# An attention and feed-forward kernel: attend behind the scores, one PSUM bank for the up blocks, and eleven w_in pieces split in the first six pairs

**Profile.** How to read it: one execution, slowest core, us unless ns; L and a number is a source line. 1 busy time by engine, 2 the same in 40 slices (tenths; PEclk the granted TensorE clock), 3 DMA queues, 4 the chain that set the end, 5 groups by cost and what they waited for, 6 DMA issues and landing times.

```text
span 1261.1 us, 18119 instructions
## 1 busy us (share of the span) xinstructions
PE 1231.7 (98%) x6240; PEld 993.3 (79%) x6240; DVE 704.4 (56%) x1434; ACT 564.0 (45%) x1164; POOL 617.8 (49%) x687
## 2 busy tenths in 40 slices
PE   5789999999999999999999999999999999999998
PEld 3667777777777777777888888888888888888887
DVE  6478777777777767777778942323223323222222
ACT  4656667666666666666533322222222222222221
POOL 4767565665655666655534433333333333333332
PEclk9889999999999999999999999999999999999999
DMA  4533234333433333342136541131131131321211
GB/s 122 158 104 87 78 112 131 91 90 102 132 107 92 122 91 103 98 144 81 34 111 206 141 139 51 51 116 43 51 117 50 47 112 50 105 64 46 80 50 59
DMA packets 150949, 118.80 MB, mean 94 GB/s; under 512 B 63680, under 2 KB 115008, under 8 KB 150848
## 3 DMA queue, kind: packets, MB, share of 16 engines
q1 hardware_dynamic: 150848, 117.55, 31.6%
HBM read 96.54 MB, written 20.97 MB: 93 GB/s over the span
## 4 chain that ended last, share of the span: by engine, by line
PE 94%; DVE 2%; POOL 2%; ACT 1%; issue 1%; DMA 0%; DVEq 0%; SPq 0%; POOLq 0%; ACTq 0%
PE psum L555 15%; PE psum L556 14%; PE psum L557 14%; PE psum L574 7%; PE psum L581 7%; PE psum L576 7%; PE psum L580 7%; PE psum L579 7%; PE psum L575 7%; PE psum L646 3%; PE psum L610 3%; PE psum L631 2%; PE psum L591 1%; POOL probs L486 1%; ACT probs L766 1%
## 5 line engine op out<-in xcount | busy, mean ns | idle before, releaser
L471 POOL TENSOR_SCALAR w_out_hi<-w_out_raw 128x512 fp32r<-128x512 f32 x192 | 138.9, 724 | 581.5 <-PE psum L581 312.5
L555 PE MATMUL psum<-x_parts,w_in_hi 128*128 128x512 f32 x768 | 308.3, 401 | 0.0
L556 PE MATMUL psum<-x_parts,w_in_hi 128*128 128x512 f32 x768 | 300.4, 391 | 0.0
L557 PE MATMUL psum<-x_parts,w_in_lo 128*128 128x512 f32 x768 | 300.2, 391 | 0.0
L473 POOL TENSOR_TENSOR w_out_lo<-w_out_raw,w_out_hi 128x512 fp32r<-128x512 f32 x192 | 261.9, 1364 | 16.0
L1012 DVE TENSOR_TENSOR g_lo<-act_a,g_hi 128x512 fp32r<-128x512 f32 x192 | 139.7, 728 | 184.9 <-ACT g_hi L807 181.6
L797 ACT ACTIVATE hs<-psum 128x512 f32<-128x512 f32 x96 | 57.4, 598 | 359.9 <-PE psum L557 359.9
L555 PEld LDWEIGHTS psum<-x_parts,w_in_hi 128*128 128x128 f32 x768 | 144.7, 188 | 34.6 <-issue 6.7
L557 PEld LDWEIGHTS psum<-x_parts,w_in_lo 128*128 128x128 f32 x768 | 144.6, 188 | 31.3
L556 PEld LDWEIGHTS psum<-x_parts,w_in_hi 128*128 128x128 f32 x768 | 145.0, 189 | 27.7
L574 PE MATMUL psum<-g_hi,w_out_hi 128*128 128x512 f32 x384 | 157.6, 411 | 1.5 <-issue 1.5
(11 more groups left out here) (76 smaller groups left out, 1641.3 us busy)
## 6 DMA issues: line engine op xcount, KB each, us to landing
w_out_raw<-in_moe_w_out_dram SPq DMA_DIRECT2D x192, 256.0 KB, 2.7
vals<-in_v_dram SPq DMA_DIRECT2D x80, 112.0 KB
w_stage<-in_moe_w_in_dram SPq DMA_DIRECT2D x32, 256.0 KB, 2.9
w_dram<-w_stage SPq DMA_DIRECT2D x16, 512.0 KB, 3.1
raw<-in_k_dram SPq DMA_DIRECT2D x96, 64.0 KB, 2.5
raw<-in_q_dram SPq DMA_DIRECT2D x96, 64.0 KB, 2.2
y_dram<-y_stage SPq DMA_DIRECT2D x24, 256.0 KB, 3.5
x_raw<-y_dram SPq DMA_DIRECT2D x6, 1024.0 KB, 5.1
```

The source lines that it names most:

```text
L555: pe.matmul(to, hi, x[:, 0, c], start=(c == 0), stop=False)
L556: pe.matmul(to, hi, x[:, 1, c], start=False, stop=False)
L557: last = pe.matmul(to, lo, x[:, 0, c], start=False, stop=(c == KC - 1))
```

**Old kernel.**

| | us |
|---|---|
| median of 3 runs (1262.34 to 1263.8) | 1262.38 |
| the profiled execution | 1262.92 |
| its span, first to last instruction | 1261.1 |
| TensorE busy | 1231.7 |
| VectorE / GpSimd / ScalarE busy | 704.4 / 617.8 / 564.0 |
| mean granted TensorE clock | 0.993 |

**Reference program.**

```python
scores = scale * q @ k.T                     # q, k, v: 4 batches, 8 heads, 768 rows, 64
keep   = is_global | is_local                # first 8 keys, and the last 96 positions
scores = where(keep, scores + bias, -1e9)    # bias falls with the distance, per head
a      = exp(scores - max(scores)); a = a / (sum(a) + 1e-9)
x      = a @ v                               # as 3072 tokens x 512
h = x @ w_in;   y   = (h * cos(h)) @ w_out   # layer 1, d_ff 2048
h = relu(y @ w_in2); out = (h * h) @ w_out2  # layer 2, d_ff 2048
```

**Change tried.**

- Attention on TensorE: in pair p, `attend` of group p+9 stands directly behind the scores of group p+11, where attend of p+10 stood at the pair's end. ScalarE's `round_x` moves behind the first `front`, VectorE's `low_x` behind `reduces`.
- Banks: all up blocks from step 2 on use bank 4, and `up(F)` for F >= 3 waits until the block before it has been copied. Bank 5 is now for the transposes of q and k (groups from 12 on) and the output of attend; 6 and 7 for scores and turned probabilities alone. `transpose_qk` waits for `low_x` of the group three before instead of for `reduces`; `scores` waits for the copies of the turned probabilities.
- w_in: the lead splits pieces 0 to 4 (`EARLY = 5`), the pairs 0 to 5 split the other eleven, one ahead of and one behind each pair's other GpSimd work; SP's loads move with them. `W2_FROM` is 6.

```diff
-        T_BANK, GEN_BANK = 6, 7
+        GEN_BANK, GEN_T_BANK = 7, 6
         def out_bank(G):
-            return 7 if G < AHEAD - 1 else 6
+            return 7 if G < AHEAD - 1 else 5
+
+        def turn_bank(G):
+            return 6 if G <= AHEAD else 5
         def hidden_bank(F):
-            return 2 + F if F < 2 else 4 + F % 2
+            return 2 + F if F < 2 else 4
-        W2_FROM = 4
+        W2_FROM = 6
+        EARLY = 5
# SyncE
-                        if G < 10:
+                        if G < EARLY + 1:
                             load_w_in(G + 1)
...
-                load_w_in(11)
                 load_w_out(2)
-                load_w_in(12)
                 load_w_out(3)
                 for p in range(L1_PAIRS):
                     pair(p, True)
-                    if p < 2:
-                        load_w_in(13 + 2 * p)
-                        if p == 0:
-                            load_w_in(14)
+                    for m in (EARLY + 2 + 2 * p, EARLY + 3 + 2 * p):
+                        if m < FC:
+                            load_w_in(m)
# GpSimd
-                    split_in(G)
+                    if G < EARLY:
+                        split_in(G)
...
-                    if p < 3:
-                        split_in(AHEAD + 2 * p)
+                    if EARLY + 2 * p < FC:
+                        split_in(EARLY + 2 * p)
                     pair(p, True)
-                    if p < 2:
-                        split_in(AHEAD + 2 * p + 1)
+                    if EARLY + 2 * p + 1 < FC:
+                        split_in(EARLY + 2 * p + 1)
# TensorE: up, transpose_qk, scores, turn_probs, pair
-                if F >= 4:
-                    pe.wait_ge(h_copied, F - 1)
+                if F >= 3:
+                    pe.wait_ge(h_copied, F)
...
                 if G > AHEAD:
-                    pe.wait_ge(scores_biased, 4 * (G - 1) + 2)
+                    pe.wait_ge(x_lo_ready, G - 2)
...
-                if G >= AHEAD:
+                if G == AHEAD:
                     pe.wait_ge(x_lo_ready, G - 1)
+                if G > AHEAD:
+                    for s in probsT_copied:
+                        pe.wait_ge(s, G - 1)
...
-                    pe.wait_ge(qkT_copied, min(G + 3, GROUPS))
                     pe.wait_ge(scores_biased, 4 * min(G + 2, GROUPS))
...
                     scores(G)
+                if window and 0 < p and G - 2 < GROUPS:
+                    attend(G - 2)
                 down(F, window)
...
                 down(F + 1, window)
-                if window and G - 1 < GROUPS:
-                    attend(G - 1)
# ScalarE, pair
+                if F + 3 < STEPS_ALL:
+                    front(F + 3)
                 if window and p > 0 and G - 2 < GROUPS:
                     round_x(G - 2)
-                if F + 3 < STEPS_ALL:
-                    front(F + 3)
# VectorE, pair
-                if window and p > 0 and G - 2 < GROUPS:
-                    low_x(G - 2)
                 if F + 2 < STEPS:
                     angle(F + 2)
                 if window and G < GROUPS:
                     reduces(G)
+                if window and p > 0 and G - 2 < GROUPS:
+                    low_x(G - 2)
```

More of the change, by code:

```diff
@@ L588, in transpose_qk @@
                 if G > AHEAD:
-                    pe.wait_ge(scores_biased, 4 * (G - 1) + 2)
+                    pe.wait_ge(x_lo_ready, G - 2)
                 for n in range(4):
-                    last = pe.transpose(psum[:, T_BANK, P * n:P * n + P], raw[:, G % 3, n // 2, n % 2], ident[:])
+                    last = pe.transpose(psum[:, turn_bank(G), P * n:P * n + P], raw[:, G % 3, n // 2, n % 2], ident[:])
                 last.then_inc(qk_transposed, 1)
@@ L617, in turn_probs @@
                 if G >= AHEAD - 1:
-                    pe.wait_ge(qkT_copied, min(G + 3, GROUPS))
                     pe.wait_ge(scores_biased, 4 * min(G + 2, GROUPS))
                 if G == GROUPS - 1:
-                    pe.wait_ge(x_lo_ready, G)
+                    for s in probsT_copied:
+                        pe.wait_ge(s, G)
                 for h in range(2):
@@ L700, in each @@
                             i, t = divmod(4 * r + n, T)
-                            last = pe.transpose(psum[:, T_BANK, P * n:P * n + P], gen_raw[:, i, t], ident[:])
+                            last = pe.transpose(psum[:, GEN_T_BANK, P * n:P * n + P], gen_raw[:, i, t], ident[:])
                         last.then_inc(gen_transposed, 1)
@@ L753, in copy_qk @@
                 ends = kq[:, j, BACK:Q_AT + 2 * P].rearrange("p (a n) -> p a n", a=2)[:, :, GLOB:]
-                last = act.copy(ends, psum[:, T_BANK].rearrange("p (a n) -> p a n", a=2))
+                last = act.copy(ends, psum[:, turn_bank(G)].rearrange("p (a n) -> p a n", a=2))
                 if r == 0:
                     last = act.copy(kq[:, j].rearrange("p (a n) -> p a n", a=2)[:, :, 0:GLOB],
-                                    psum[:, T_BANK, None, 0:GLOB].to_broadcast((P, 2, GLOB)))
+                                    psum[:, turn_bank(G), None, 0:GLOB].to_broadcast((P, 2, GLOB)))
                 last.then_inc(qkT_copied, 1)
@@ L1102, in each @@
                         dve.wait_ge(gen_transposed, 3 * (PAIRS * b + j) + r + 1)
-                        dve.tensor_copy(gen_qkT[:, 4 * P * r:4 * P * (r + 1)], psum[:, T_BANK]).then_inc(gen_qkT_copied, 1)
+                        dve.tensor_copy(gen_qkT[:, 4 * P * r:4 * P * (r + 1)], psum[:, GEN_T_BANK]).then_inc(gen_qkT_copied, 1)
                 def unit(b, j, h, t, n):
```

**Outcome.** New time over old: 0.9887, so faster.

| | before | changed |
|---|---|---|
| median, us | 1262.7 | 1248.2 (4 runs, 1246.7 to 1251.2) |
| profiled execution, us | 1262.92 | 1248.4 |
| its span, us | 1261.1 | 1246.6 |
| ratio, with 95% interval | | 0.9887 (0.9867 to 0.9906) |
| first up block starts at, us | 63.88 | 60.62 |

The changed kernel is 1.1% faster. 1248.6 was forecast.

What follows compares the result with a forecast made beforehand. TensorE, 98% busy, bounds the kernel; gains must come from its idle time, half clock or own work. Savings of 3.3 + 3.3 + 7.2 = 13.8 us give 1248.6 us; range 1240.5 to 1257, 8 in 10.

Steps and rivals of the forecast that it cites:

- Splits leave the lead: Lead, before the first up block: w_in splits taken off GpSimd's chain of waits save 3.3 us, between 1.5 and 4.5.
- Pair 0 and pair 1: First two pairs: transposes stop waiting for VectorE's reduces, new waits take part back; 3.3 us saved, between 1.3 and 4.4.
- The wait ahead of up(3): Ahead of pair 0: up(3) waits 0.8 us for front(2), covered by the 1.51 us wait ahead of down(0).
- Attend behind the scores: Pairs 1 to 36 on TensorE: one entry and one restart saved, 0.20 us a pair, 7.2 us, between 3.2 and 14.4.
- (a): Joint of scores and attend: saves only its lower bound, 4 us less gained, 1252.6 us; chance 0.13.
- (b): Joint of scores and attend: needs no gap of its own, 0.40 us saved a pair, 1241.4 us; chance 0.12.
- One bank: Steady pairs: up blocks wait for ScalarE's copy out of the single bank, 1.5 us of cover left, cost 0.
- Rival (d): Steady pairs: single bank binds in every pair, VectorE beside GpSimd splits the likely cause; slower, 1278 us; chance 0.07.
- Pieces in pairs 0 to 5, W2_FROM, SyncE's queue: Moved w_in splits and loads cost nothing, under 2.5 us of cover a pair on GpSimd.
- Rival (c): Early waits only change places: clock falls in pair 0's two new waits, lead gains 1.5 us; 1252.4 us; chance 0.13.

**Why the prediction was right, point by point.**

- **Splits leave the lead: 3.3 forecast, 3.3 in the trace, 4.2 by the median of the part alone.** That the trace gives just 3.3 is luck: other traces with the same lead give 3.0 to 4.9, the upper end beyond the stated 4.5. The hand walk had the attend of group 7 2.9 us sooner; it started at 55.78 instead of 59.01, 3.2 us. What was next late came as said, and more of it: the chain of waits of the changed kernel from 36 to 58 us is led by the q load:

```profile
43.89 0.47 SPq L274
44.37 0.04 issue
44.41 2.20 DMA raw<-in_q_dram
...
48.41 2.81 DMA raw<-in_q_dram
...
52.55 1.89 ACT probs L771 x8
...
55.78 1.97 PE psum L651 x16
```

  The mechanism was told too narrowly: I counted a w_in load in SyncE's queue as 0.9 us on one group. The order on GpSimd, which was my whole chain, gives 2.4 of the 4.2 us; the other 1.8 I put down to the loads. The chain of the kernel before with move_tail moved shows them on the way, but no run takes the loads alone away. The clock gave nothing at the attend of group 7 (1.97 us, half clock again).
- **Pair 0 and pair 1: 3.3 forecast, 2.8 measured.** The walk was right in each step: a wait of 1.4 ahead of turn_probs (1.38), of 2.3 ahead of up(5) (1.88), the clock did not fall. The wait ahead of up(3) was covered, as said: down(0)'s wait shrank from 1.51 to 0.5 us. But the cause was incomplete. I put the gain to the banks; with the banks alone and attend in its old place it is nil by the medians (a new wait of 2.84 us and half clock behind it take it back). And only 0.9 us of the gain is idle time, the rest hangs on the clock. The prediction said so ("2 us of it are gone" if it falls), and it fell in one of the six traces with these two waits, the one with move_tail moved, which cost 1.4 us. That it stayed up in the profiled run is in part luck.
- **Attend behind the scores: 7.2 forecast, 8.4 measured.** The joint costs what scores to down cost, 0.29 us, as taken. The term was mis-sized by 0.03 us a pair in the mean. The entry and the restart are 0.20; in the pair shown the rest is in the up block behind a down, whose twelve matmuls start within 2.49 us (204.91 to 207.40) against 2.63 before (199.31 to 201.94), 0.14 instead of the 0.11 of one restart:

```profile
201.94 0.39 PE L557 MATMUL psum<-x_parts,w_in_lo 128*128 128x512 f32 x1
```
  In the twelve pairs with the 128-row attend it is 0.27 in all; I had read only a pair of the other kind, and why these save more stays open. Rivals (a) and (b) fall with this: neither a restart nor a free joint.
- **One bank: cost 0 forecast, 0 measured**, and the point from which it costs was placed at 1.5 us; the runs place it between 1.1 and 2.3, in keeping with the 1.0 to 1.6 us of cover. The forecast 1.5 us was the upper part of that range. Rival (d) exists beyond it and not here. Its named cause did appear: VectorE is busy 26 us longer than with attend in its old place, and in the pair shown above its first angle step takes 1.50 us while GpSimd splits, and 0.41 for the next step F, with GpSimd idle. It was absorbed:

```profile
205.00 1.50 DVE L997 TENSOR_SCALAR turns<-hs 128x512 f32<-128x512 f32 x1
...
211.21 0.41 DVE L997 TENSOR_SCALAR turns<-hs 128x512 f32<-128x512 f32 x1
```
- **Pieces in pairs 0 to 5, W2_FROM, SyncE's queue: nothing forecast, nothing found.** No matmul waits for w_in_lo in any of the traces; one weight load did, 0.2 us, with attend at the pair's end.
- Rival (c), the early waits that only change places with a fall of the clock, did not come in the changed kernel's trace; it did in those of the kernel with attend at the pair's end and of the changed kernel with move_tail moved.

The profiled run was forecast at 1249.1 and took 1248.4 us. Behind this small error stand 1.2 us more from the joints and 0.5 us less in the first pairs, which cancel in part; the terms were good to 20% in this one trace, and the half clock moves the first two by more than that.

**What to carry to other kernels.**

Small matmuls of other tile forms cost more at their borders than inside: put them together. Price a border from the distances between the starts of the matmuls on its two sides (here 0.09 us over the pace at the entry, 0.11 to 0.14 at the restart); the load engine's gap tells which block it belongs to. Before a buffer is made single, list for every use the distance between the release and the next need in the trace before; above the smallest distance the cost begins at once and in every round. When taking work off a chain helps, change its place in the order and its loads separately as well: two bounds that lie close together hide each other, and moving either alone shows little. And read a term of 1 to 2 us from more than one trace before you call it confirmed.

**What was not expected of the hardware.**

- The 0.29 and 0.17 us gaps of the weight loads do not depend on what follows: the same behind scores before a full-width block and before attend, the same behind attend before a full-width block and before scores.
- The same waits do not always have the same clock behind them. Waits of 1.38 and 1.88 us on TensorE, with 3.9 us of work between them, left the clock at its full level in the changed kernel's trace and in four others, and in the trace with move_tail moved half clock began in the same place (93.5 us), for 3.4 us. The wait of 2.0 us ahead of the attend of group 7 was followed by half clock in the changed kernel's trace (that attend took 1.97 us) and not with attend ahead of the scores (1.09 us), though both have the same lead. A wait of 2.84 us, behind one of 1.36, was followed by half clock in the one trace that has it (the matmuls behind took 0.63 instead of 0.39 us).
- VectorE did the same 1434 instructions in 704.4 us before, 736.8 in the changed kernel, 767.9 with attend ahead of the scores and 710.7 with attend in its old place. Which of them run beside GpSimd's is the likely cause (1.50 against 0.41 us above); it is not shown for all of them.
